# TensorE's program of the experts as a loop of two experts a round, with expert 0's rare tiles in front

## The edit

TensorE's program of experts 1 to 6 becomes a loop of three rounds with two experts in each; expert 7 is written out behind it. Each expert reads its row count itself, ahead of its branches, and waits on semaphore values computed from the loop's register. Expert 0 is taken out on all engines: its rare second and third tiles stand in front, in a branch of their own and flipped one by one, and its first tile follows without a branch; the last three splits of dense weights and expert 1's rows move in between its two halves on ScalarE and VectorE. In the down products of flipped tiles (`flip_down`), the products with the high part of g come first and wait for ScalarE alone, those with the low part follow for each half. GpSimd no longer waits for expert 6's scatter ahead of expert 7's.

```diff
         def w1_ready(engine, e, f):
 
-            if e < FIRST:
-                engine.wait_ge(s_wl1, NF + e * NFE + f + 1)
+            if isinstance(e, int) and e == 0:
+                engine.wait_ge(s_wl1, NF + f + 1)
             else:
-                engine.wait_ge(s_wl1e, (e - FIRST) * NFE + f + 1)
+                engine.wait_ge(s_wl1e, (e - 1) * NFE + f + 1)
...
             pool.sem_inc(s_rows, C_ROWS)
             pool.sem_inc(s_gone, C_GONE)
+            pool.sem_inc(s_wl1e, NFE)
...
-                if e:
+                if 0 < e < E - 1:
 
                     pool.wait_ge(s_out, e * 16 * GT)
                     pool.sem_inc(s_gone, 1)
...
+            with act.If(rows[0] < P + 1):
+                act.sem_inc(s_fc[2], 2)
+                act.sem_inc(s_yo, GT - 1)
+            with act.Else():
+                for i in range(1, GT):
+                    xe_high(0, i, bank[8 - i])
+                for i in range(1, GT):
+                    flip_high(0, i)
+                for i in range(1, GT):
+                    y_copy(0, i)
+            for c in range(2 * NF - 3, 2 * NF):
+                split_high(c)
+            flip_high(0, 0, (0,))
+            xe_high(1, 0, bank[X_BANK[0]])
+            flip_high(0, 0, (1,))
+            for i in range(1, GT):
+                xe_high(1, i, bank[X_BANK[i]])
+            act.sem_inc(s_mgh, NFE)
+            w1_and_y(0)
+
+            for e in range(1, E):
...
+            keep_meta(0)
+            with dve.If(rows[0] < P + 1):
+                dve.sem_inc(s_fr[2], 2)
+                dve.sem_inc(s_fl, 2)
+            with dve.Else():
+                for i in range(1, GT):
+                    xe_low(0, i, bank[8 - i])
+                for i in range(1, GT):
+                    for half in range(2):
+                        flip_relu(0, i, half)
+                    for half in range(2):
+                        flip_low(0, i, half)
+            flip_relu(0, 0, 0)
+            for c in range(2 * NF - 3, 2 * NF):
+                split_low(c)
+            flip_relu(0, 0, 1)
+            flip_low(0, 0, 0)
+            xe_low(1, 0, bank[X_BANK[0]])
+            flip_low(0, 0, 1)
+            for i in range(1, GT):
+                xe_low(1, i, bank[X_BANK[i]])
+            keep_meta(1)
+
+            for e in range(1, E):
...
-            def expert_up(e, f, n):
+            def expert_up(e, f, n, b):
                 s = e * NFE + f
-                slot = s % SLOTS
+                slot = b * NFE + f
                 w1_ready(pe, e, f)
-                if s >= 4:
-
-                    pe.wait_ge(s_mgl, s - 3 + C_MGL)
-                if e and f < 4:
+                pe.wait_ge(s_mgl, s - 3 + C_MGL)
+                if f < 4:
                     flip_banks_free(e, f)
                 for kc in range(KC):
                     w = slice(kc * P, (kc + 1) * P)
                     for i, (a, x) in enumerate(((wh, xeh), (wh, xel), (wl, xeh))):
-                        last = mm(bank[f % 4][:, 0:n], a[:, slot, w], x[:, e % 2, kc, 0:n],
+                        last = mm(bank[f % 4][:, 0:n], a[:, slot, w], x[:, b, kc, 0:n],
                                   start=kc == 0 and i == 0, stop=kc == KC - 1 and i == 2)
                 last.then_inc(s_mh, 1)
...
+            def flip_down_high(e, i, half, b):
+
+                if half == 0:
+                    if later(e):
+                        turned(e, i)
+                        y_bank_free(e, i)
+                    else:
+                        pe.wait_ge(s_ayo, ET)
+                pe.wait_ge(s_fc[i], 2 * e + half + 1)
+                for f in range(half * HF, (half + 1) * HF):
+                    s = e * NFE + f
+                    pe.wait_ge(s_wl2, s + NF + 1)
+                    for w in (wh, wl):
+                        mm(bank[4 + i][:, 0:DM], egh[:, f, i * P:(i + 1) * P], w[:, b * NFE + f, W1:CW],
+                           start=f == 0 and w is wh, stop=False)
+
+            def flip_down_low(e, i, half, b):
+
+                for f in range(half * HF, (half + 1) * HF):
+                    s = e * NFE + f
+                    if i == 2:
+
+                        pe.wait_ge(s_fl, 2 * e + half + 1)
+                    elif i:
+
+                        pe.wait_ge(s_fl1, half + 1)
+                    else:
+                        pe.wait_ge(s_mgl, s + 1 + C_MGL)
+                    last = mm(bank[4 + i][:, 0:DM], egl[:, f, i * P:(i + 1) * P], wh[:, b * NFE + f, W1:CW],
+                              start=False, stop=f == NFE - 1)
+                    if i == 0:
+                        last.then_inc(s_step, 1)
+                if i and half:
+                    last.then_inc(s_yd[i], 1)
+
+            def flip_down(e, i, b=0):
+                for half in range(2):
+                    flip_down_high(e, i, half, b)
+                    flip_down_low(e, i, half, b)
...
             early_down(1, 0)
             pe.wait_ge(s_cnti, 2)
-            rows = []
+            rows_0 = rows_of(pe, 0)
             for f in range(1, NFE):
-                rows.append(rows_of(pe, f - 1))
                 early_down(1, f)
-            rows.append(rows_of(pe, E - 1))
-            assert E == NFE
             for f in range(NFE):
                 if f == NFE - 2:
 
-                    for i in range(GT - 1):
-                        turn_xe(0, i, bank[6 + i])
+                    turn_xe(0, 0, bank[6])
                 early_down(0, f)
 
-            for e in range(E):
-                with pe.If(rows[e] < P + 1):
-                    pe.wait_ge(s_tel, e * GT + GT - 1)
+            pe.sem_inc(s_mh, NFE)
+            with pe.If(rows_0 < P + 1):
+                pe.sem_inc(s_fh[2], 2)
+                pe.sem_inc(s_ft[2], 2)
+                for i in range(1, GT):
+                    no_tile(i)
+            with pe.Else():
+                pe.wait_ge(s_tel, 1)
+                for i in range(1, GT):
+                    turn_xe(0, i, bank[8 - i])
+                for i in range(1, GT):
+                    for half in range(2):
+                        flip_up(0, i, half)
+                    flip_turn(0, i)
+                    flip_down(0, i)
+            for half in range(2):
+                flip_up(0, 0, half)
+            pe.sem_inc(s_w1free, 1)
+            flip_turn(0, 0, (0,))
+            for i in range(GT):
+                if i < 2:
+                    y_bank_free(1, GT - 1 - i)
+                if i == 0:
+                    pe.wait_ge(s_tel, 1)
+                    pe.wait_ge(s_ayo, ET)
+                turn_xe(1, i, bank[X_BANK[i]], 1)
+            flip_turn(0, 0, (1,))
+            flip_down(0, 0)
+
+            def expert(e, b):
+
+                rows = rows_of(pe, e)
+                with pe.If(rows < P + 1):
+                    pe.wait_ge(s_tel, (e - 1) * GT + GT)
                     pe.sem_inc(s_mh, NFE)
                     for half in range(2):
-                        flip_up(e, 0, half)
-                        if e == 0 and half == 0:
-                            turn_xe(0, 2, bank[6])
+                        flip_up(e, 0, half, b)
                     flip_turn(e, 0, (0,))
-                    if e < E - 1:
+                    if more(e):
                         for i in range(GT):
-                            if e:
-                                x_bank_free(e, i)
-                            turn_xe(e + 1, i, bank[X_BANK[i]])
+                            x_bank_free(e, i)
+                            turn_xe(e + 1, i, bank[X_BANK[i]], 1 - b)
                     flip_turn(e, 0, (1,))
                     no_tile(1)
                 with pe.Else():
-                    pe.wait_ge(s_tel, e * GT + GT - 1)
+                    pe.wait_ge(s_tel, (e - 1) * GT + GT)
                     pe.sem_inc(s_fh[0], 2)
                     pe.sem_inc(s_ft[0], 2)
-                    expert_ups(e, 2 * P)
-                    expert_down(e, 1)
-                with pe.If(rows[e] < 2 * P + 1):
+                    expert_ups(e, 2 * P, b)
+                    expert_down(e, 1, b)
+                with pe.If(rows < 2 * P + 1):
                     pe.sem_inc(s_w1free, 1)
-                    pe.sem_inc(s_fh[1], 2)
+                    pe.sem_inc(s_fh[2], 2)
                     no_tile(2)
-                    expert_down(e, 0, range(HF + 1))
-
-                    pe.wait_ge(s_mgl, e * NFE + NFE + C_MGL)
-                    pe.sem_inc(s_ft[1], 2)
-                    expert_down(e, 0, range(HF + 1, NFE))
+                    flip_down(e, 0, b)
+                    pe.sem_inc(s_ft[2], 2)
                 with pe.Else():
                     for half in range(2):
-                        flip_up(e, 2, half)
+                        flip_up(e, 2, half, b)
                     pe.sem_inc(s_w1free, 1)
-                    expert_down(e, 0, range(HF))
+                    expert_down(e, 0, b, range(HF))
                     flip_turn(e, 2)
-                    expert_down(e, 0, range(HF, NFE))
```

(64 more changed lines are left out.)

104 lines of the change are left out of this document (51 added, 53 removed).

## The computation

```python
def _moe2_ref(x, w_gate, w1, w2, capacity):
    logits = x @ w_gate
    expert_idx = np.argmax(logits, axis=1)
    gate_w = probs[np.arange(N), expert_idx]
...
    for i in range(N):
        e = expert_idx[i]
        if counts[e] < capacity:
            disp[e, counts[e]] = x[i]
...
    h = np.maximum(np.einsum('ecd,edf->ecf', disp, w1), 0.0)
    y = np.einsum('ecf,efd->ecd', h, w2)
...
            out[i] = gate_w[i] * y[expert_idx[i], pos[i]]
```

## The kernel as it stood

| | |
|---|---|
| time, median of 3 runs | 434.99 us (433.43 to 435.9) |
| time of the profiled execution | 433.0 us |
| its span | 431.3 us |
| mean granted TensorE clock | 0.991 |
| PE busy | 407.6 us (95%) |
| DVE busy | 263.5 us (61%) |
| ACT busy | 195.5 us (45%) |
| POOL busy | 228.2 us (53%) |

### One profiled run, no edit

How to read it: one execution, slowest core, us unless ns; L and a number is a source line. 1 busy time by engine, 2 the same in 40 slices (tenths; PEclk the granted TensorE clock), 3 DMA queues, 4 the chain that set the end, 5 groups by cost and what they waited for, 6 DMA issues and landing times.

```text
span 431.3 us, 9203 instructions
## 1 busy us (share of the span) xinstructions
PE 407.6 (95%) x3200; PEld 389.3 (90%) x3200; DVE 263.5 (61%) x525; ACT 195.5 (45%) x446; POOL 228.2 (53%) x239
## 2 busy tenths in 40 slices
PE   5799999999999999999999999999699999999892
PEld 5698889999999999999999999987699999998672
DVE  6898867676436334353444796756586695726850
ACT  2889943433311114011142433425668777437840
POOL 3999725554322533126254593142939476437942
PEclk9999999999999999999999999999899999999997
DMA  6996035444990100001000455059575685817400
GB/s 244 403 370 217 3 82 165 131 135 152 362 358 3 53 2 0 0 0 55 0 0 4 129 154 171 18 144 388 176 254 161 234 258 185 277 25 244 140 29 10
DMA packets 34339, 61.89 MB, mean 144 GB/s; under 512 B 4798, under 2 KB 27310, under 8 KB 34288
## 3 DMA queue, kind: packets, MB, share of 16 engines
q1 hardware_dynamic: 31280, 55.92, 39.3%
q0 software_dynamic: 3008, 5.29, 3.6%
HBM read 47.92 MB, written 15.18 MB: 146 GB/s over the span
## 4 chain that ended last, share of the span: by engine, by line
PE 59%; PEld 15%; issue 7%; POOL 5%; DVE 5%; ACT 4%; DMA 2%; PEldq 0%; POOLq 0%; ACTq 0%; DVEq 0%
PE bank L1374 23%; PE bank L1359 23%; PEld bank L1593 7%; PEld bank L1555 6%; ACT scores L676 3%; POOL w_low L633 3%; PE bank L1480 2%; PE bank L1490 2%; DMA out<-y_out,token 2%; PEld bank L1617 1%; PE bank L1326 1%; DVE scores L956 1%; POOL out L609 1%; DVE w_low L1145 1%; PE bank L1617 1%
## 5 line engine op out<-in xcount | busy, mean ns | idle before, releaser
L551 POOL TENSOR_TENSOR g_low<-act_full,g_high 128x384 fp32r<-128x384 f32 x63 | 63.7, 1011 | 113.7 <-ACT g_high L705 113.7
L705 ACT ACTIVATE g_high<-act_full 128x384 fp32r<-128x384 f32 x64 | 33.7, 526 | 148.9 <-DVE act_full L1020 136.3
L1359 PE MATMUL bank<-x_split,w_high 128*128 (+1 forms) x384 | 98.3, 337 | 0.0
L1014 DVE TENSOR_SCALAR neg<-bank,alpha_sb 128x384 f32<-128x384 f32 x64 | 39.3, 614 | 78.0 <-PE bank L1359 78.0
L1359 PEld LDWEIGHTS bank<-x_split,w_high 128*128 128x128 f32 x384 | 69.0, 188 | 0.2 <-issue 0.2
L633 POOL TENSOR_TENSOR w_low<-w_raw,w_high 128x384 fp32r<-128x384 f32 x48 | 50.5, 1086 | 33.5 <-ACT w_high L798 33.5
L1374 PE MATMUL bank<-w_high,g_high 128*128 128x384 f32 x189 | 65.0, 344 | 0.0
L1359 PE MATMUL bank<-x_split,w_low 128*128 (+1 forms) x192 | 64.4, 336 | 0.0
L1374 PE MATMUL bank<-w_high,g_low 128*128 128x384 f32 x189 | 63.8, 338 | 0.0
L1374 PE MATMUL bank<-w_low,g_high 128*128 128x384 f32 x189 | 63.8, 337 | 0.0
L933 DVE TENSOR_TENSOR w_low<-w_raw,w_high 128x384 fp32r<-128x384 f32 x44 | 35.5, 812 | 10.5 <-ACT w_high L659 10.5
(11 more groups left out here) (164 smaller groups left out, 846.3 us busy)
## 6 DMA issues: line engine op xcount, KB each, us to landing
w_raw<-chunks SPq DMA_DIRECT2D x96, 192.0 KB, 4.1
w_raw<-chunks SPq DMA_DIRECT2D x32, 384.0 KB, 3.5
rk_in<-att_rk SPq DMA_DIRECT2D x12, 704.0 KB, 6.4
routed_rows<-fill SPq DMA_DIRECT2D x1, 5211.0 KB, 16.8
xe<-routed_rows SPq DMA_DIRECT2D x7, 579.0 KB, 4.5
v_in<-att_v SPq DMA_DIRECT2D x12, 200.0 KB, 6.1
out<-fill SPq DMA_DIRECT2D x1, 2304.0 KB, 23.4
x_split<-x_split POOLq DMA_DIRECT2D x18, 48.0 KB, 2.5
```

Of the source, the lines that this page charges most:

```text
L551: pool.tensor_tensor(gl[:, f % 4, :], act_full[:, f % 2, :], gh[:, f % 4, :].bitcast(f32), ALU.subtract).then_inc(s_gl, 1)
L705: act.activation(gh[:, f % 4, :], act_full[:, f % 2, :], ACT.Copy).then_inc(s_gh, 1)
L1014: dve.tensor_scalar(neg[:, f % 2, :], h, 0.0, alpha_sb[:, f:f + 1], ALU.min, ALU.mult)\
L1359: last = mm(bank[f % 4][:, 0:G], a[:, f, w], x[:, kc, bass.ds(g * G, G)], start=kc == 0 and i == 0, stop=kc == KC - 1 and i == 2)
```

## Timing with the edit

Run time went down by 0.6%.

The kernel after takes 431.96 us (median of 18 runs, 430.65 to 433.91) against 434.87 us before (18 runs, 433.43 to 435.98): a ratio of 0.994, 95% interval 0.9928 to 0.9953. It is 2.9 us faster, where 432 us were forecast.

What follows compares the result with a forecast made beforehand. The prediction took TensorE to set the pace in the expert part. Gains of 5.5 us (3.4, 1.5, 0.6) less losses of 2.5 us (1.5, 1) gave 3 us off 435.0: 432 us, range 427 to 440 us.

Steps and rivals of the forecast that it cites:

- the largest term: TensorE's gaps without a visible wait and the low clock after them: half of 6.8 us back, 3.4 us.
- three others: High part first 1.5 us gained, GpSimd's dropped wait at the end 0.6 us gained, row counts 1.5 us lost.
- Half of the gaps and of the low clock behind them comes back: TensorE, before experts 1 and 6: shorter text and expert 0's rare tiles moved return 3.4 of 2.8 + 1.1 + 1.2 + 1.7 us.
- the gaps are instruction fetches: TensorE's stops of 2.8, 1.2 and 1.1 us, with no wait shown or in the code, were taken for fetching of instructions.
- High part first is worth 1.5 us: Down products of flipped tiles: high part first hides 1.5 us of 1.8 us in four waits for low parts.
- 0.6 us at the end: GpSimd no longer waits for expert 6's scatter, so its last issue follows the last copy sooner: 0.6 us gained.
- 1.5 us lost to row counts read ahead of the branches: Seven row counts at 0.31 us each make 2.2 us; queued matmuls may cover a third, leaving 1.5 us lost.
- the waits on computed values: TensorE's loop, several in every step of three matmuls: would push toward slower; no size given.
- 1 us lost to the splits in the middle of expert 0: Three splits of weights, 3.9 us on DVE, now stand between expert 0's two halves: 1 us lost.
- The strongest way to the other side: Both loop jumps back fetched anew at 2.8 + 1.7 us each, and none of the 3.4 us returns: 444 us.

## Looking back

### Why the prediction was right, and where its terms were not

The forecast was 432 us, 3 us faster, and 431.96 us were measured (434.87 us before). That the two agree within 0.1 us is luck: the largest term was too small, three others came to nothing or next to nothing, and one of 4 to 5 us was missing. What the forecast had right is the direction and the cause of the gain, the gaps in which TensorE waits for nothing that the profile shows. The main cause is expert 0: with its rare tiles in front and its first tile free of a branch, and no loop, no new order in the other one-tile experts and no moved signal, the kernel took 429.1 us against 434.7 us of before beside it. The change gave a good part of its gain away by moving a signal: with the place of the signal and the order of the products undone it took 427.85 us against 434.51 us of before beside it, 6.7 us less, and with the order alone undone 431.84 us.

- **Half of the gaps and of the low clock behind them comes back, 3.4 of 6.8 us, by the shorter text and expert 0's new place.** The mechanism was right, the size too small. In the profiles experts 0 and 1 together went from 34.9 to 29.9 us, 4.9 us less: the gaps of 2.8 and 1.1 us and the low clock behind them (1.6 us, 2.2 us in a second execution) gone, less 0.6 us by which expert 0 is longer than that, with the splits in its middle. The loop has a smaller part in it than the forecast had assumed: written out for the compiler, the same kernel has no gap before expert 1 either, only one of 1.9 us before expert 6, and takes 433.35 us, 1.4 us more. In the profile of before the gap of 1.2 us before expert 6 cost nothing: experts 5 and 6 took 23.36 us together with it and 23.33 us after without it. VectorE took up expert 6 13.68 us behind the start of expert 5 in either, since by the code it waits there for ScalarE's splits of expert 7's weights. With the loop written out and its gap of 1.9 us the two experts took 24.9 us.
- **That the gaps are instruction fetches** was taken from "waits for nothing". The packets of the instruction queue support it: 31 on q8 before, 30 with the loop written out, 22 after, and none between 340 and 414 us in the loop against 9 before; the gap before expert 6 is there in the kernels that fetch there and gone in the loop. Packets start at 300.2 and 304.0 us in the profile of before, beside the gaps 301.7 to 302.9 and 304.1 to 306.9 us. It isn't proof: packets also start 1 to 3 us ahead of the entries of experts 2 to 5, where TensorE doesn't stand still, and why only some fetches are waited for stays open. The Trainium skill, page "Runtime: NRT & Kernel Launch", section "Instruction fetch mechanics", says that the program is streamed in blocks of 16 KiB and that a taken branch to a block that isn't there forces a fetch before execution goes on. On the size of the blocks the trace agrees: 0.51 MB in 31 packets are 16 KB each. That section also says that the instruction memory is only two such blocks and that no instruction cache benefits from locality, although it gives TensorE's as 128 KiB. Here two rounds of a loop fetched nothing on q8, after five packets from 304 to 339 us in the first; two blocks could not hold that, 128 KiB could, and the measurement decides.
- **High part first is worth 1.5 us.** Wrong: with the order alone undone the kernel took 431.84 us against 431.96 us. The waits at the first down products of experts 5 to 7 were 1.5 us together with the old order and 1.3 us with the new one: TensorE still stood still there, though no longer for the low parts. With a one-tile expert computed wholly in one branch, so that none stands between its transposes and its down products, experts 5 and 7 took 0.3 us less each. That points to the second branch, and not to the low part, for this much of the wait; what holds the rest isn't shown.
- **0.6 us at the end** for GpSimd's wait: wrong. In the profiles the end is 0.3 us shorter (last scatter 1.8 us after the last matmul before, 1.5 us after), but with the wait put back it is 1.5 us too, and the kernel took 432.27 us, not told apart from 431.96 us.
- **1.5 us lost to row counts read ahead of the branches.** Wrong in the kernel after: no gap stands at an expert's entry, and expert 1 takes 17.93 us, as experts 2 and 3 did before. It shows only where no matmuls are queued: 2.0 us for loop entry, row count, branch and waits when the splits were put behind expert 0. Nor do the waits on computed values cost anything that can be seen: with the signal early experts 2 and 3 took 17.9 to 18.1 us inside the loop and 17.9 us written out.
- **1 us lost to the splits in the middle of expert 0.** True as far as it goes, and half of the story. Expert 0 took 12.0 us where 15.35 - 2.8 - 1.1 = 11.45 us would be left. In the other kernels with the same expert 0 it took 11.0 to 12.5 us, depending on when the load of those weights lands for which ScalarE waits (2.7 us in the profile of after), and 14.0 us in one execution with a low clock. But these are expert 1's weights, and the loop waits for all of them at its entry: with the splits behind expert 0 again the kernel took 436.0 us, 3.4 to 4.1 us more.
- **Missed: the moved signal.** The forecast had no term for it, though it stands in the diff. TensorE tells ScalarE of the turns of a third tile that isn't there after 24 matmuls instead of after 15. ScalarE, which works through that tile on stale data, waits 5.1 us in place of 2.7, and VectorE takes up the next expert 2.6 us behind TensorE's first matmul of it in place of 1.0. Experts 2, 3 and 4 grew by 4.7 us together. Only that signal moved, in the kernel before: 439.4 us instead of 434.5. Only the work on the missing tile skipped, in the kernel after: 427.7 us.
- **The strongest way to the other side,** both jumps back fetched anew, which gave 444 us and so lay beyond the forecast's own upper bound of 440 us, did not happen: neither expert behind a jump back (3 and 5) has a gap at its entry, and nothing was fetched on q8 in the second and third round.

The gains of expert 0's new place (5.5 us) and of the loop (about 1.3 us), less the signal (4.0 us by 431.84 against 427.85 us, 4.9 us in the kernel before), leave 1.9 to 2.8 us; 2.9 us were measured.

### What to carry to other kernels

When a diff reorders an engine's work, list the signals that stood between its instructions and ask for each who waits for it, above all the signals sent for work that isn't done; moving one by nine matmuls cost 4 to 5 us here, more than the loop brought (about 1.3 us). A gap with nothing to wait for costs its own length and then the low clock behind it (2.8 us, then 1.6 to 2.2 us), unless another engine was late anyway: look at which engine would have been ready next before counting it as a gain. Row counts, branches and the loop's entry cost nothing that could be seen behind queued matmuls here, and 2.0 us behind a wait with nothing queued; so see that the last full wait ahead of them is satisfied early.

### What the runs showed of the hardware that was not expected

- The gaps are the same from one execution to the next (2.8, 1.2 and 1.1 us twice); the granted clock behind them differs, 0.88 or 0.76 over 301 to 315 us, which made expert 1 19.5 or 20.1 us long.
- Rounds two and three of a loop with two experts' text fetched nothing on q8, which the packet counts mark as TensorE's instruction queue: no packet from 340 to 414 us, 8 with the loop written out.
- An increment of a semaphore that stands by itself in TensorE's program is done well ahead of the matmuls queued in front of it: in the kernel after it stands at 318.1 us, and the last of the 24 matmuls in front ends at 321.4 us.
- In four profiles a copy of 128 x 3 numbers on VectorE in expert 6 (the gate) took 1.05 us where it took 0.15 us after. In two of the four no gap stood before expert 6, and there that expert was 1.0 us longer (13.7 us against 12.7). What stretches the copy was not tested.
